# Attention, routed experts and a gated MLP on one core: other issue places and queues for the experts' weight matrices

## The chip, the core and the metric

The program runs on one core of a Trainium2 chip. TensorE multiplies, VectorE (DVE) and ScalarE (ACT) work element by element, GpSimd (POOL) does scatters, and SyncE (SP) issues most of the transfers. The metric is the device time of one execution in microseconds.

## What is computed

Three parts follow each other: windowed attention (4 x 576 rows, 8 heads of 64), a mixture of 8 experts in which each row goes to at most one expert, and an MLP with a gated activation.

```python
mask = (rel >= 0) & (rel < window)                  # window = 64
attn = exp(scores - max) / sum ; x = attn @ v       # 2304 rows of 512
do_compute = (x @ w_skip) > 0                       # the other rows pass through
e_idx = np.argmax(xc @ w_gate, axis=1)
h = np.maximum(xc[mask] @ w1[e], 0.0)               # w1[e]: 512 x 1024
y[mask] = gate_w[mask, None] * (h @ w2[e])          # w2[e]: 1024 x 512
out[do_compute] = xc + y
h = x @ w_in ; g = h * clip(h + 3, 0, 6) / 6 ; return g @ w_out
```

Everything is float32. Each expert has two matrices, w1 and w2, of 2 MB each, so 4 MB an expert.

## The kernel before, in words

**Attention** runs over 18 tiles of 128 rows. While it runs, GpSimd scatters the finished rows of a tile, sorted by expert, to `x_rows` in device memory (`scatter`). The scatters of the first nine tiles count on `s_scatw`, the others on `s_scat`.

**Experts.** After the routing table `tbl` is known, every engine walks over the experts in the same order (`expert_tiles`), in tiles of 64 rows with both halves of a row side by side. For a tile TensorE multiplies w1 with the turned rows (`xeT`, line 984), turns the rows of the next tile (`transpose_x`, line 955, which waits for their transfer `xin`), and multiplies `hT` with w2 (line 996). It waits for w1 ahead of an expert's first tile (`wait_w1`) and for w2 ahead of line 996 (`wait_w2`). SyncE loads the rows of one tile ahead (`load_rows`, line 540); it may do so when the rows before have been turned and VectorE has copied them (`s_xet`, `s_xmid`).

**Weights.** There are three pairs of buffers; expert e uses pair `e % 3` (`load_w1`, line 320; `load_w2`, line 323). Pair 2 lies in the memory that holds the attention's rows `xall` until all scatters have landed. SyncE issues the first expert's matrices at the end of its attention program, waits for the first nine scatters, issues the rows of the first tile and then the second expert's matrices. ScalarE issues the third expert's matrices after the first tile, and after the last tile of expert e (it waits for `s_y`) those of expert e + 3, which go into the pair that expert e has just left.

**MLP.** It loads six tiles of 128 rows (`xn`, `x_first`), then runs in rounds whose matrices SyncE loads two rounds ahead.

The order within a queue is the order of the code; nothing plans it. The numbers of experts below count the program's order, from 0.

Of the kernel before, what the change touches and what calls it, by code (L numbers as in the profile page):

```python
# [5 lines left out]
def attention_moe_mlp_kernel(nc, q, k, v, moe_w_skip, moe_w_gate, moe_w1, moe_w2,  # L6
# [16 lines left out]
    DM = H * D  # L23
    N = B * S
    NE, _, F = moe_w1.shape
    F2 = moe2_w_in.shape[1]
    P = 128
    W = 64
    KH = 2 * W
    NT = N // P  # L30
# [30 lines left out]
    with ctx:  # L61
# [3 lines left out]
        def sem(name):  # L65
            return ctx.enter_context(nc.semaphore(name))
# [175 lines left out]
        s_scat = sem("s_scat")  # L242
# [11 lines left out]
        s_wp1 = [sem(f"s_wp1_{i}") for i in range(3)]  # L254
        s_wp2 = [sem(f"s_wp2_{i}") for i in range(3)]
# [44 lines left out]
        LEAD, NTW = NE // 2, 9  # L300
# [13 lines left out]
        def fixed(eng):  # L314


            eng.sem_inc(s_step, 1)

        def load_w1(eng, e, signal):
            eng.dma_start(w1s[e % 3][:, :, :], moe_w1[SEQ[e]].rearrange("(c p) f -> p c f", p=P)).then_inc(signal, 16)  # L320

        def load_w2(eng, e, signal):
            eng.dma_start(w2s[e % 3][:, :, :], moe_w2[SEQ[e]].rearrange("(c p) f -> p c f", p=P)).then_inc(signal, 16)
# [130 lines left out]
        def expert_tiles(eng, bounds):  # L454

            first, end, ahead = bounds
            for e in range(NE):
                yield e, first, end
                first, end = end, ahead
                ahead = tile_bound(eng, e + 3) if e + 3 <= NE else None  # L460
# [48 lines left out]
        def _(sp):  # L509
# [22 lines left out]
                    load_qk(n)  # L532
                load_v(T)
            load_w1(sp, 0, s_wp1[0])
            load_w2(sp, 0, s_wp2[0])

            def load_rows(row):

                for h in range(2):
                    sp.dma_start(xin[h * ET:(h + 1) * ET, :], x_rows[row, h * HW:(h + 1) * HW]).then_inc(s_xin, 16)  # L540
# [22 lines left out]
            sp.wait_ge(s_ready, later)  # L563
            fixed(sp)
            load_rows(slice(R0, R0 + ET))
            load_w1(sp, 1, s_wp1[1])
            load_w2(sp, 1, s_wp2[1])
            sp.wait_ge(s_tbl, 1)
            for e, first, end in expert_tiles(sp, first_bounds(sp)):
                base = R0 + e * R  # L570
# [544 lines left out]
        def _(sc):  # L1115
# [86 lines left out]
            def w_high(it):  # L1202
                sc.wait_ge(s_wir[it % 2], 48 * (it // 2 + 1))
                if it >= 2:
                    sc.wait_ge(s_m, made(it - 1, 0 if plain(it - 1) else 1) - 1)
                sc.copy(w_hi[it % 2][:, 0:3, :, :].rearrange("p w c m -> p (w c m)"),
                        wir[it % 2][:, 1:4, :, :].rearrange("p w c m -> p (w c m)")).then_inc(s_whi, 1)

            def w_rest_high(it):
                if plain(it):  # L1210
                    sc.copy(w_hi[it % 2][:, 3, :, :], wir[it % 2][:, 0, :, :]).then_inc(s_whi, 1)
                else:
                    sc.wait_ge(s_ws, 4 * summed_before(it) + 4)
                    sc.copy(w_hi[it % 2][:, 3:7, :, :].rearrange("p w c m -> p (w c m)"),
                            wcm[:, :, :, :].rearrange("p w c m -> p (w c m)")).then_inc(s_whi, 1)

            def o_high(it):
                sc.wait_ge(s_wor[it % 2], 16 * (it // 2 + 1))
                if it >= 2:
                    sc.wait_ge(s_l2, l2_before(it - 1))  # L1220
                    if (it - 2) % FP == FP - 1:
                        sc.wait_ge(s_sum, MT * ((it - 2) // FP + 1))
                sc.copy(o_hi[it % 2][:, :, :].rearrange("p u n -> p (u n)"),
                        wor[it % 2][:, :, :].rearrange("p u n -> p (u n)")).then_inc(s_ohi, 1)
# [6 lines left out]
            def tile_of_expert(g):  # L1231

                for m in range(FC // 2):
                    sc.wait_ge(s_h, g * (FC // 2) + m + 1)
                    sc.activation(hT[:, 2 * m:2 * m + 2, :], bank[m % 4][:, 0:2 * ET].rearrange("p (f s) -> p f s", f=2),  # L1235
                                  ACT.Relu).then_inc(s_hc, 1)
                sc.wait_ge(s_xet, g + 2 + XT0)
                take_xe()

            for e, first, end in expert_tiles(sc, bounds):  # L1240
                if e == 0:
                    tile_of_expert(0)
                    sc.wait_ge(s_scat, 16 * (NT - NTW))
                    load_w1(sc, 2, s_wp1[2])
                    load_w2(sc, 2, s_wp2[2])
                    first = 1
                with sc.Fori(0, end - first) as t:
                    tile_of_expert(first + t)
                if e == 4:
                    w_high(0)  # L1250
                    w_rest_high(0)
                elif e == 5:
                    o_high(0)
                elif e == 6:
                    w_high(1)
                    w_rest_high(1)
                if e + 3 < NE:
                    sc.wait_ge(s_y, end)
                    fixed(sc)
                    load_w1(sc, e + 3, s_wp1[e % 3])  # L1260
                    load_w2(sc, e + 3, s_wp2[e % 3])


            def take_x(G, i):
# [597 lines left out]
```

## Time and profile before

| what | value |
|---|---|
| median of 3 runs | 660.19 us (660.16 to 670.58) |
| profiled execution | 659.19 us, its span 657.6 us |
| attention, until the first line 984 | 0 to 119.1 us |
| experts | 119.1 to 263.1 us |
| MLP | 263.1 to 657.6 us |
| TensorE busy | 627.4 us (95%) |
| mean granted clock of TensorE | 0.99 of full speed |

The experts' tiles, by the issues of ScalarE and the chain of waits:

| expert | 0 | 1 | 2 | 3 | 4 | 5 | 6 | 7 |
|---|---|---|---|---|---|---|---|---|
| tiles | 5 | 1 | 2 | 3 | 2 | 2 | 1 | 1 |
| last tile ends, us | 168.5 | 176.2 | 192.5 | 215.6 | 231.8 | 247.7 | 255.4 | 263.1 |

Times of the trace count from the start of its span. "The first tile" is that of expert 0. The chain of waits follows the work back from the last instruction; where it names a transfer, the engine behind it had nothing else to do. The DMA issues are in the program's order on each queue; the time to landing is from the issue to the last byte.

### The profile page before, as it was taken

How to read it: one execution, taken by the hardware profiler on the slowest of the kernel's cores; microseconds unless marked ns; L12 is line 12 of the kernel's file. 1: busy time of each engine (PE TensorE's matmuls, PEld its weight loads, DVE VectorE, ACT ScalarE, POOL GpSimd, SP SyncE). 2: the span in 40 equal slices, each digit the busy share in tenths (PEclk: the TensorE clock that was granted, in tenths of full speed). 3: DMA queues.
4: the chain of work that ended last, by engine and by line, in shares of the span. 5: the costliest groups of instructions: out<-in, count | busy, mean ns of one | idle time of the engine just before them, and what ended most of it. 6: DMA issues, size and time to landing. Idle time of an engine off the chain costs nothing.

```text
span 657.6 us, 17120 instructions
## 1 busy us (share of the span) xinstructions
PE 627.4 (95%) x6454; PEld 547.2 (83%) x6454; DVE 396.9 (60%) x1067; ACT 320.9 (49%) x674; POOL 90.9 (14%) x160
## 2 busy tenths in 40 slices
PE   7799996499999999999999999999999999999998
PEld 6688875478778787988888898888888988988986
DVE  2688887211111123687777678877776888777753
ACT  3798886011111222755555557555544575444433
POOL 4423454321111111100000003100000030000000
PEclk9999999789999999999999999999999999999999
DMA  9877849991797996322222224322222233222102
GB/s 162 171 170 166 196 117 380 365 325 41 244 381 266 311 336 205 93 64 81 81 80 65 65 64 147 128 80 81 81 64 65 65 130 95 65 64 66 33 0 97
DMA packets 114131, 93.56 MB, mean 142 GB/s; under 512 B 62892, under 2 KB 90032, under 8 KB 114064
## 3 DMA queue, kind: packets, MB, share of 16 engines
q1 hardware_dynamic: 97696, 56.10, 31.0%
q10 hardware_dynamic: 12720, 25.58, 11.1%
q0 software_dynamic: 3648, 11.00, 4.4%
q8 instruction: 41, 0.67, 0.4%
q14 instruction: 26, 0.21, 0.1%
HBM read 80.08 MB, written 12.97 MB: 142 GB/s over the span
## 4 chain that ended last, share of the span: by engine, by line
PE 84%; DMA 7%; DVE 5%; issue 1%; ACT 1%; SPq 1%; DVEq 0%
PE bank L1083 31%; PE av L1025 28%; PE av L996 7%; PE bank L984 7%; DMA xin<-x_rows 6%; PE av L841 3%; DVE sm L1450 2%; PE bank L797 2%; PE bank L857 2%; PE bank L782 2%; PE av L955 1%; DVE xall L1463 1%; PE av L1012 1%; PE bank L887 1%; DMA qraw<-in_q 1%
## 5 line engine op out<-in xcount | busy, mean ns | idle before, releaser
L1083 PE MATMUL bank<-o_hi,g_lo 128*128 128x512 f32 x288 | 114.1, 396 | 0.0
L1083 PE MATMUL bank<-o_hi,g_hi 128*128 128x512 f32 x288 | 113.9, 395 | 0.0
L1083 PE MATMUL bank<-o_lo,g_hi 128*128 128x512 f32 x288 | 113.5, 394 | 0.0
L1025 PE MATMUL av<-xc_hi,w_hi 128*128 128x384 f32 x344 | 89.5, 341 | 0.0
L1025 PE MATMUL av<-xc_hi,w_lo 128*128 128x384 f32 x344 | 88.3, 337 | 0.0
L1025 PE MATMUL av<-xc_lo,w_hi 128*128 128x384 f32 x344 | 88.2, 337 | 0.0
L1749 DVE TENSOR_TENSOR g_lo<-act,g_hi 128x384 fp32r<-128x384 f32 x96 | 53.4, 556 | 43.6 <-ACT g_hi L1318 40.4
L1318 ACT CAST g_hi<-act 128x384 fp32r<-128x384 f32 x96 | 49.4, 515 | 51.4 <-DVE act L1742 49.4
L1025 PEld LDWEIGHTS av<-xc_hi,w_hi 128*128 128x128 f32 x344 | 63.0, 188 | 13.2 <-DVE act L1742 0.9
L1308 ACT ACTIVATE rel<-hq,half 128x384 f32<-128x384 f32 x60 | 37.0, 617 | 70.4 <-DVE hq L1735 70.4
L1235 ACT ACTIVATE hT<-bank 128x128 f32<-128x128 f32 x68 | 18.3, 277 | 104.0 <-PE bank L984 104.0
L984 PEld LDWEIGHTS bank<-xeT,w1s 128*64 128x64 f32 x2176 | 66.5, 138 | 2.5 <-issue 0.2
L984 PE MATMUL bank<-xeT,w1s 128*64 128x64 f32 x2176 | 66.6, 222 | 0.0
L1083 PEld LDWEIGHTS bank<-o_hi,g_lo 128*128 128x128 f32 x288 | 54.1, 188 | 12.9
L996 PE MATMUL av<-w2s,hT 128*64 128x256 f32 x544 | 64.4, 391 | 0.0
L1025 PEld LDWEIGHTS av<-xc_lo,w_hi 128*128 128x128 f32 x344 | 62.6, 188 | 0.0
L1025 PEld LDWEIGHTS av<-xc_hi,w_lo 128*128 128x128 f32 x344 | 62.4, 188 | 0.0
L1083 PEld LDWEIGHTS bank<-o_lo,g_hi 128*128 128x128 f32 x288 | 54.3, 189 | 6.5
L1083 PEld LDWEIGHTS bank<-o_hi,g_hi 128*128 128x128 f32 x288 | 54.1, 188 | 6.2
L996 PEld LDWEIGHTS av<-w2s,hT 128*64 128x64 f32 x544 | 38.7, 140 | 21.0 <-issue 4.7
L1128 ACT ACTIVATE pr<-sm,mx 128x128 f32<-128x128 f32 x144 | 45.7, 395 | 2.3 <-DVE mx L1450 2.3
L1742 DVE SCALAR_TENSOR_TENSOR act<-rel,hq 128x384 f32<-128x384 f32 x60 | 33.5, 558 | 16.7 <-ACT rel L1308 15.1
(182 smaller groups left out, 912.1 us busy)
## 6 DMA issues: line engine op xcount, KB each, us to landing
w1s<-in_moe_w ACTq DMA_DIRECT2D x6, 2048.0 KB, 10.2
w2s<-in_moe_w ACTq DMA_DIRECT2D x6, 2048.0 KB, 17.4
wor<-in_moe_w_out SPq DMA_DIRECT2D x24, 512.0 KB, 3.7
wir<-in_moe_w_in SPq DMA_DIRECT2D x24, 256.0 KB, 4.2
wir<-in_moe_w_in SPq DMA_DIRECT2D x48, 128.0 KB, 4.1
qraw<-in_q SPq DMA_DIRECT2D x36, 128.0 KB, 3.4
vnow<-in_v SPq DMA_DIRECT2D x36, 128.0 KB, 3.4
kraw<-in_k SPq DMA_DIRECT2D x34, 128.0 KB, 3.6
```

The lines of the kernel that those rows point to most:

```text
L782: last = pe.transpose(dst[:, pi * P:(pi + 1) * P], src[:, 2 * pi:2 * pi + 2, :].rearrange("p h d -> p (h d)"), ident[:, :])
L841: last = pe.matmul(av[x * W:(x + 1) * W, h // HP, at0:at0 + VW], prT[T % 2][:, h, x * W:(x + 1) * W], (vnow if x else vprev)[:, T % 3, h, ...
L984: last = pe.matmul(bank[m % 4][x * W:(x + 1) * W, (f % 2) * ET:(f % 2 + 1) * ET], w1s[e % 3][:, c, cols:cols + W], xeT[:, c % 2, c // 2, : ...
L996: last = pe.matmul(bank[6][x * ET:(x + 1) * ET, 0:DH], hT[:, f, :], w2s[e % 3][:, f, x * DH:(x + 1) * DH], start=(f == 0), stop=(f == FC - 1))
L1025: last = pe.matmul(into[:, 0:GN], a[it % 2][:, W_AT[w], c, :], b[:, X_AT[x], c, :], start=(n == 0 and fresh), stop=(n == 3 * XQ * len(pair ...
L1083: last = pe.matmul(bank[tile][:, :], a[c][:, i * P:(i + 1) * P], b[it % 2][:, units(it)[c], :], start=(p == 0 and c in (0, 2) and n == 0), ...
L1128: last = sc.activation(pr[T % 2][:, h, :], sm[:, h, :], ACT.Exp, scale=-1.0, bias=mx[T % 2][:, h:h + 1])
L1235: sc.activation(hT[:, 2 * m:2 * m + 2, :], bank[m % 4][:, 0:2 * ET].rearrange("p (f s) -> p f s", f=2), ACT.Relu).then_inc(s_hc, 1)
L1308: sc.activation(rel[n % 2][:, :], quarter(it, c), ACT.Relu, scale=1.0 / 6.0, bias=half[:, :]).then_inc(s_rel, 1)
L1318: sc.copy(g_hi[c][:, :], act[n % 2][:, :]).then_inc(s_ghi, 1)
L1742: dve.scalar_tensor_tensor(out=act[n % 2][:, :], in0=rel[n % 2][:, :], scalar=1.0, in1=quarter(it, c), op0=ALU.min, op1=ALU.mult).then_inc ...
L1749: dve.tensor_tensor(g_lo[c][:, :], act[n % 2][:, :], g_hi[c][:, :].bitcast(fp32), ALU.subtract).then_inc(s_glo, 1)
```

## The change

Where the matrices are issued changes; their number and the arithmetic do not.

- SyncE issues only w1 of expert 0 in its attention program. w2 of expert 0 is issued after the rows of the first tile, and w1 of expert 1 behind it.
- w2 of expert 1 goes to ScalarE, after the first tile.
- After the last tile of expert e ScalarE issues the matrices of expert e + 2, not e + 3. The first of these waits for the last scatters too.

```diff
--- before.py
+++ after.py
@@ -532,7 +532,6 @@
                     load_qk(n)
                 load_v(T)
             load_w1(sp, 0, s_wp1[0])
-            load_w2(sp, 0, s_wp2[0])
 
             def load_rows(row):
 
@@ -563,8 +562,8 @@
             sp.wait_ge(s_ready, later)
             fixed(sp)
             load_rows(slice(R0, R0 + ET))
+            load_w2(sp, 0, s_wp2[0])
             load_w1(sp, 1, s_wp1[1])
-            load_w2(sp, 1, s_wp2[1])
             sp.wait_ge(s_tbl, 1)
             for e, first, end in expert_tiles(sp, first_bounds(sp)):
                 base = R0 + e * R
@@ -1240,9 +1239,7 @@
             for e, first, end in expert_tiles(sc, bounds):
                 if e == 0:
                     tile_of_expert(0)
-                    sc.wait_ge(s_scat, 16 * (NT - NTW))
-                    load_w1(sc, 2, s_wp1[2])
-                    load_w2(sc, 2, s_wp2[2])
+                    load_w2(sc, 1, s_wp2[1])
                     first = 1
                 with sc.Fori(0, end - first) as t:
                     tile_of_expert(first + t)
@@ -1254,11 +1251,13 @@
                 elif e == 6:
                     w_high(1)
                     w_rest_high(1)
-                if e + 3 < NE:
+                if e + 2 < NE:
+                    if e == 0:
+                        sc.wait_ge(s_scat, 16 * (NT - NTW))
                     sc.wait_ge(s_y, end)
                     fixed(sc)
-                    load_w1(sc, e + 3, s_wp1[e % 3])
-                    load_w2(sc, e + 3, s_wp2[e % 3])
+                    load_w1(sc, e + 2, s_wp1[(e + 2) % 3])
+                    load_w2(sc, e + 2, s_wp2[(e + 2) % 3])
 
 
             def take_x(G, i):
```

On SyncE, from the end of its attention program on, before (`w1s_49` and `w2s_50` are pair 0, `w1s_51` and `w2s_52` pair 1, `w1s_97` and `w2s_98` pair 2):

```order
L320 DMA w1s_49<-in_moe_w 128x4x1024
L323 DMA w2s_50<-in_moe_w 128x8x512
L561 TENSOR_LOAD whole [waits s_whole]
L561 ISA x2
L540 DMA xin<-x_rows 64x260 [waits s_scatw,s_ready]
L540 DMA xin<-x_rows 64x260
L320 DMA w1s_51<-in_moe_w 128x4x1024
L323 DMA w2s_52<-in_moe_w 128x8x512
```

and now:

```order
L320 DMA w1s_49<-in_moe_w 128x4x1024
L560 TENSOR_LOAD whole [waits s_whole]
L560 ISA x2
L539 DMA xin<-x_rows 64x260 [waits s_scatw,s_ready]
L539 DMA xin<-x_rows 64x260
L323 DMA w2s_50<-in_moe_w 128x8x512
L320 DMA w1s_51<-in_moe_w 128x4x1024
```

The matrix w2 of expert 0 has moved behind the wait for the scatters and the rows, and the last of the four has left this queue.

On ScalarE, around the first tile and behind expert 0's last tile, before:

```order
L1235 ACTIVATE hT<-bank 128x128 [waits s_h] x4
L1200 COPY xeT<-av 128x256 [waits s_xet]
L320 DMA w1s_97<-in_moe_w 128x4x1024 [waits s_scat]
L323 DMA w2s_98<-in_moe_w 128x8x512
```

```order
L1200 COPY xeT<-av 128x256 [waits s_xet]
L1247 ISA
L1247 COMPARE_AND_BRANCH
L320 DMA w1s_49<-in_moe_w 128x4x1024 [waits s_y]
L323 DMA w2s_50<-in_moe_w 128x8x512
```

and now:

```order
L1234 ACTIVATE hT<-bank 128x128 [waits s_h] x4
L1199 COPY xeT<-av 128x256 [waits s_xet]
L323 DMA w2s_52<-in_moe_w 128x8x512
```

```order
L1199 COPY xeT<-av 128x256 [waits s_xet]
L1244 ISA
L1244 COMPARE_AND_BRANCH
L320 DMA w1s_97<-in_moe_w 128x4x1024 [waits s_scat,s_y]
L323 DMA w2s_98<-in_moe_w 128x8x512
```

After the first tile one matrix is issued where there were two. Behind expert 0 it is now pair 2 (expert 2), where it was pair 0 (expert 3).

On ScalarE behind the last tile of expert 5, before:

```order
L1200 COPY xeT<-av 128x256 [waits s_xet]
L1247 ISA
L1247 COMPARE_AND_BRANCH
L1223 CAST o_hi_91<-wor_89 128x1024 [waits s_wor0]
L448 TENSOR_LOAD tbl
L448 ISA x2
```

and now:

```order
L1199 COPY xeT<-av 128x256 [waits s_xet]
L1244 ISA
L1244 COMPARE_AND_BRANCH
L1222 CAST o_hi_91<-wor_89 128x1024 [waits s_wor0]
L320 DMA w1s_51<-in_moe_w 128x4x1024 [waits s_y]
L323 DMA w2s_52<-in_moe_w 128x8x512
L448 TENSOR_LOAD tbl
L448 ISA x2
```

Here the last expert's matrices are issued, which before were issued behind expert 4.

## Rows read from the trace of the kernel before

**Rows 1.** The page: part 1's line of TensorE.

```profile
PE 627.4 (95%) x6454; PEld 547.2 (83%) x6454; DVE 396.9 (60%) x1067; ACT 320.9 (49%) x674; POOL 90.9 (14%) x160
```

**Rows 2.** Chain that ended last: start us, us, what.

```profile
118.93 12.51 DMA xin<-x_rows
132.17 5.55 PE av L996 x32
...
141.81 3.60 PE av L996 x32
```

**Rows 3.** Timeline of TensorE: start, length, line, operation [idle before, releaser].

```profile
119.11 3.95 PE L984 MATMUL bank<-xeT,w1s 128*64 128x64 f32 x128
...
131.48 0.69 PE L955 MATMUL av<-ident,xin 128*128 128x128 f32 x2 [8.42 <-DMA xin<-x_rows]
```

**Rows 4.** Windows: stretch, length, busy time of the engines, granted clock, DMA share, GB/s.

```profile
119.00:120.00 1.00, 1.00 (x31) 0.89 (x32) 0.09 (x1) 0.00 (x0) 0.85 (x1) 0.99 1.06 433
125.50:126.00 0.50, 0.00 (x0) 0.00 (x0) 0.00 (x0) 0.00 (x0) 0.00 (x0) 0.84 1.00 393
136.00:136.50 0.50, 0.50 (x8) 0.35 (x6) 0.00 (x0) 0.00 (x0) 0.00 (x0) 0.92 1.17 344
168.00:170.00 2.00, 2.00 (x63) 1.86 (x61) 0.48 (x1) 0.00 (x0) 0.00 (x0) 1.00 0.13 20
```

**Rows 5.** Waits of all engines, 132 to 266 us: waiter, releaser, us in total, times, longest.

```profile
PE av L955 <- DMA xin<-x_rows: 1.6, 4, 0.7
```

**Rows 6.** Timeline of SyncE's queue: start us, us, line, operation.

```profile
96.33 0.62 SPq L320 DMA_DIRECT2D w1s<-in_moe_w  x1
97.00 0.51 SPq L323 DMA_DIRECT2D w2s<-in_moe_w  x1
108.41 1.14 SPq L540 DMA_DIRECT2D xin<-x_rows  x2
109.59 0.60 SPq L320 DMA_DIRECT2D w1s<-in_moe_w  x1
110.24 0.65 SPq L323 DMA_DIRECT2D w2s<-in_moe_w  x1
```

**Rows 7.** Issue to landing, the w2s transfer of 97.0.

```profile
DMA to landing us min/median/max: 17.0/17.0/17.0
```

**Rows 8.** Issue to landing, the w2s transfer of 110.2.

```profile
DMA to landing us min/median/max: 20.9/20.9/20.9
```

**Rows 9.** Timeline of GpSimd's queue at the ninth scatter.

```profile
101.31 0.97 POOL L687 DMA_INDIRECT x_rows<-xall,pos  x1 [0.30 <-issue]
```

**Rows 10.** Waits of SyncE's queue, 96 to 135 us.

```profile
SPq L317 <- DMA x_rows<-xall,pos: 9.9, 1, 9.9
```

**Rows 11.** Issue to landing, the scatter of 90.6.

```profile
DMA to landing us min/median/max: 3.6/3.6/3.6
```

**Rows 12.** Timeline of ScalarE's queue (its weight issues).

```profile
169.08 1.10 ACTq L323 DMA_DIRECT2D w2s<-in_moe_w  x1
...
176.37 0.38 ACTq L320 DMA_DIRECT2D w1s<-in_moe_w  x1
176.77 0.84 ACTq L323 DMA_DIRECT2D w2s<-in_moe_w  x1
...
232.30 0.91 ACTq L323 DMA_DIRECT2D w2s<-in_moe_w  x1
```

**Rows 13.** Issue to landing, the w2s transfer of 169.1.

```profile
DMA to landing us min/median/max: 16.0/16.0/16.0
```

**Rows 14.** Issue to landing, the w2s transfer of 232.3.

```profile
DMA to landing us min/median/max: 17.7/17.7/17.7
```

**Rows 15.** Issue to landing, the w2s transfer of 176.8.

```profile
DMA to landing us min/median/max: 20.3/20.3/20.3
```

**Rows 16.** Chain that ended last, 240 to 268 us.

```profile
247.68 3.73 PE bank L984 x128
```

**Rows 17.** Timeline of SyncE's queue, 250 to 262 us.

```profile
253.07 1.44 SPq L607 DMA_DIRECT2D xn<-x_rows  x3
```

## The prediction, made before the changed kernel ran

> **What bounds the kernel now.** I read the page first: TensorE is busy 627.4 of 657.6 us [rows 1], so almost nothing but its idle time, or a slower clock, can move the end. The chain of waits then shows where it idles. It has one long piece that is not work, 12.51 us of the transfer `xin` [rows 2], and the timeline of TensorE shows what that costs: the first layer of the first tile ends at 119.11 + 3.95 = 123.06, and the rows of the second tile come only in time for 131.48, after 8.42 us of idle [rows 3]. The windows add a second price: the granted clock leaves full speed (2.4 GHz) for 1.2 GHz between 125.5 and 126 (mean 0.84 there, so at 125.84, 2.8 us into the idle time) and comes back between 136 and 136.5 [rows 4]. So the second layer of the first tile takes 5.55 us where that of the next takes 3.60 [rows 2]: 1.95 us more. After that TensorE waits for rows 1.6 us in all until 266 us [rows 5], and for a weight matrix never. The experts' part is thus 17 tiles of 7.70 us (from 141.81 back to the first layer's start, 132.17 + 5.55 = 137.72, is 4.09, and the second layer is 3.60) plus that one hole.
>
> Why the rows are late stands in SyncE's timeline. They are issued up to 118.93 [rows 2], behind four matrices [rows 6]. The second of these lands at 97.00 + 17.0 = 114.0 [rows 7], the fourth at 110.24 + 20.9 = 131.1 [rows 8], and the rows follow at 131.4: on this queue they come in order.
>
> **The change, part by part.** The arithmetic is the same; three things happen.
>
> *1. One matrix less ahead of the rows.* w1 of expert 0 stays at 96.33. w2 of expert 0 now waits behind the ninth scatter, as the second expert's w1 did. Behind that wait are queued the first rows, two matrices, and the second rows. The scatter is issued at 101.31 [rows 9], and SyncE's wait for it, 9.9 us [rows 10], ends in the issue at 108.41 [rows 6]. With lighter traffic a scatter lands 3.6 us after its issue [rows 11], so the first rows are issued at 105 at the earliest and 108.4 at the latest. I take 107, near the late half, because w1 of expert 0 still fills the engines until about 114.0 less the 6.0 to 8.5 us that one matrix takes (half of 12.0, below, and half of 131.1 - 114.0), that is 105.5 to 108. The new pair is then issued 1.2 us behind the rows, at 108.2, and flows 1.5 us later, at 109.7 (when a pair is issued behind the tile that ends at 168.5, the stretch 168 to 170 moves only 20 GB/s [rows 4]; the 1.5 us is an estimate from that). Before, the pair ahead of the second rows began at 114.0. That is 4.3 us earlier, but the scatters that shared the engines with the tail of the second matrix now share them with the new pair; I take 3.0 us. Bounds: 1.5 (issue at 108.4 and the same sharing) and 6.6 (issue at 105, nothing lost). So the hole shrinks from 8.4 to 5.4 us. It is still longer than 2.8 us, so the clock still falls and the 1.95 us stay. w2 of expert 0 is first in its pair and lands by about 118, before line 996 needs it at 128. w2 of expert 1, now on ScalarE at about 129, has four tiles of 7.70 us as cover. What is late next: the third tile's rows, which also wait for GpSimd; they are needed only some 9 us (5.55 + 3.6) after the second's, and rows under such load kept TensorE waiting 0.7 us at most [rows 5]. **Term: -3.0 us.**
>
> *2. The third expert's matrices.* Before, they were issued at 132, with four tiles ahead. Now ScalarE issues them after expert 0's last tile, so they have expert 1 as cover, and that is one tile. The same place shows what a pair takes from idle engines: w2 is issued at 169.08, 0.55 us after the tile's end, and lands 16.0 us later [rows 12, 13]; other pairs took 17.7 us [rows 14]. TensorE needs this w2 one tile and one first layer after the end, at 7.70 + 4.09 = 11.8 us, and has it at 16.55 to 18.25. That is a wait of 4.75 to 6.45 us, in two parts (w1, then w2). It hides the row wait of up to 0.7 us that stood there [rows 5]. **Term: +4.5 us.** Each part is about 2 to 3 us, next to the 2.8 us after which the clock fell; I count nothing for the clock here, and up to 3.9 in the range.
>
> The next ones are covered. Expert 3's pair is issued behind expert 1 at +7.7 and is through the queue 12.0 us after the one ahead (176.77 + 20.3 = 197.1, less 169.08 + 16.0 = 185.1 [rows 12, 13, 15]), at +28.5 from expert 0's end; it is needed at +31.9. Experts 4, 5 and 6 have three, two and two tiles as cover: for two tiles w2 is needed at 15.4 + 4.1 = 19.5 us and lands by 18.2. ScalarE's issues themselves cost nothing new, since `hT` of the next tile was behind such an issue before.
>
> *3. The last expert's matrices.* Before, they were issued behind expert 4 (232.30 [rows 12]) and had three tiles. Now they are issued behind expert 5, at 247.68 [rows 16], and expert 6 is one tile. So w2 is again needed 11.8 us after that. It is worse placed than in part 2. The queue still holds the pair of expert 6 until about 2.2 us after expert 5's end (18.2 us after its own issue, expert 5 taking 15.9). And 5.4 us after that end SyncE begins to issue the MLP's first six tiles of rows (253.07 [rows 17]), 1.6 MB, and 1 MB of the MLP's matrices, on the same engines. Lower bound: the 16.5 us of an idle start, a wait of 4.7. Upper: a pair in 10.9 us (4.2 MB at 385 GB/s, between the 393 and 344 of [rows 4]) behind 2.2, and all of the other 2.6 MB and the rows ahead of it, 22 us, a wait of 10.4. Between them I take equal shares of the two queues, since SyncE's rows kept landing while ScalarE's pairs were in flight, with 1.6 us of wait in all [rows 5], and the pairs were not much longer for it: w2 then comes at about 20 us, a wait of 8. **Term: +8.0 us.** Here one part of the wait is over 4 us, so the clock falls once more and the second layer costs **+1.95 us**, as in [rows 2]. The MLP's own rows have this wait as cover.
>
> Sum: -3.0 + 4.5 + 8.0 + 2.0 = **+11.5 us**. The profiled execution took 659.19, so the changed kernel takes **670.7 us**. The median before is 660.19, 1.0 above the profiled execution, so that is 1.6% slower than the median.
>
> On the sharing, the Trainium skill bears ("DMA: Bandwidth & Descriptors", section "Queues, rings and completion order"): each DMA engine goes round the queues that hold work, a packet at a time. By that rule the term would be 8 to 8.6 us, and were ScalarE's pair served first, near 5. The trace agrees as far as it goes: rows landed during pairs of the other queue and not behind them.
>
> **The rivals.**
>
> *The clock falls in every gap, and the queue is full at the end* (slower by over 2%). The place is expert 2: if its two waits are longer than the 2.8 us seen, or close together enough to be felt, each costs 1.95 us; with a wait of 5.5 there and 9.5 at the end, the start giving 2: -2 + 5.5 + 3.9 + 9.5 + 2 = +18.9, 678 us. It decides from 14.2 us on (673.4). For it: 18.2 us for three of the pairs and an idle time on the edge. Against: two parts of about 2.5 us with 4 us of work between. 0.25.
>
> *The pairs land sooner than before*, as nothing else is in flight behind expert 0. The highest stretch shows 433 GB/s [rows 4]; at that rate 4.2 MB take 9.7 us, and with the 1.5 us ahead expert 2's w2 is there at 11.7, no wait. The last pair would cost some 3, no fall of the clock, and the start gives 3 to 5: 658 us. Against: the cleanest pair took 16.5 us, not 11. 0.1. The Trainium skill has a rule that goes this way ("DMA: Bandwidth & Descriptors", section "Anatomy of one DMA"): about 2 us and the bytes at 436 GB/s, given for GpSimd's path, which makes an estimate of 11.6 us for a pair and next to no wait at expert 2, about 659 us in all. The trace does not agree, with 16.5 us.
>
> *The hole at the start closes.* If the first rows go out at 105 and the scatters take less, it shrinks by over 5.6 us, the clock stays up, and the start gives 8 to 10.4; then -9 + 4.5 + 8 + 2 = +5.5, 664.7 us. It needs 4.2 MB and nine scatters to land by 125.8. 0.08.
>
> *Faster by over 2%*, under 647: the whole hole is 10.4 us, so even with no late matrix at all it isn't reached. 0.01.
>
> The forecast has 0.56 and lies between 663 and 675 by itself.
>
> **How the numbers follow.** 2% of the median, 13.2 us, is about what a measurement of this kernel tells from no change. The range of 660 to 677 leaves out half of the case of early pairs and the upper half of the case of every gap. Faster 0.01; slower by over 2% the clock's rival and a little of the forecast's own upper end, 0.27; within 2% the rest, 0.72.
>
> **What would show it.** Profile of the changed kernel: first rows issued near 107, line 955 of the second tile waiting 5 to 6 us instead of 8.4, the layer behind it still 5.5 us. TensorE waiting for w1 and then w2 at the third and at the last expert, 2 to 3 us each at the former and together 8 at the latter, and a granted clock of half in the last expert's second layer. No wait for weights at experts 3 to 6. The forecast is wrong if pairs land within 12 us of their issue, if the wait at the start goes below 2.8 us, or if line 955 of the third tile waits.

## The result, and the profile after it

The changed kernel takes 673.2 us (median of four runs, 670.0 to 677.6), the kernel before 660.6 beside it. The ratio is 1.0208, 95% interval [1.0159, 1.0256]: slower, and about as much as the 2% line. (Ratios and intervals here and below go by the undisturbed runs of each kernel, so they can differ a little from the quotient of the medians.) The forecast was 670.7 us with a range of 660 to 677. The profiled execution took 673.46 us with a span of 671.8 (before: 657.6), so the spans differ by 14.2 us, and the two traces can be laid over each other.

TensorE's own rows after the change, expert by expert; the bracket is the idle time ahead of a group and what ended it (line 983 is an expert's first layer, 995 its second, 954 the turning of the next tile's rows):

```profile
118.56 3.95 PE L983 MATMUL bank<-xeT,w1s 128*64 128x64 f32 x128
130.84 0.69 PE L954 MATMUL av<-ident,xin 128*128 128x128 f32 x2 [8.33 <-DMA xin<-x_rows]
```

```profile
178.02 3.95 PE L983 MATMUL bank<-xeT,w1s 128*64 128x64 f32 x128 [2.46 <-DMA w1s<-in_moe_w]
181.90 0.44 PE L954 MATMUL av<-ident,xin 128*128 128x128 f32 x2
183.84 3.67 PE L995 MATMUL av<-w2s,hT 128*64 128x256 f32 x32 [1.50 <-DMA w2s<-in_moe_w]
```

```profile
255.31 3.67 PE L995 MATMUL av<-w2s,hT 128*64 128x256 f32 x32
262.12 5.28 PE L983 MATMUL bank<-xeT,w1s 128*64 128x64 f32 x128 [3.13 <-DMA w1s<-in_moe_w]
267.32 0.44 PE L954 MATMUL av<-ident,xin 128*128 128x128 f32 x2
271.83 5.45 PE L995 MATMUL av<-w2s,hT 128*64 128x256 f32 x32 [4.07 <-DMA w2s<-in_moe_w]
```

The first fence answers to [rows 3]: the hole is 8.33 us, where it was 8.42. The second shows waits for expert 2's two matrices, 2.46 and 1.50 us, and a second layer at its usual 3.67. The third shows expert 7: 3.13 us for w1, a first layer of 5.28 us where 3.95 is usual, 4.07 us for w2, and a second layer of 5.45.

ScalarE's weight issues, which answer to [rows 12], and the time from w2's issue to its landing for the one at 251.8:

```profile
167.98 0.39 ACTq L320 DMA_DIRECT2D w1s<-in_moe_w  x1
...
175.68 0.38 ACTq L320 DMA_DIRECT2D w1s<-in_moe_w  x1
...
195.34 0.38 ACTq L320 DMA_DIRECT2D w1s<-in_moe_w  x1
...
218.60 0.44 ACTq L320 DMA_DIRECT2D w1s<-in_moe_w  x1
...
235.74 0.38 ACTq L320 DMA_DIRECT2D w1s<-in_moe_w  x1
...
251.41 0.39 ACTq L320 DMA_DIRECT2D w1s<-in_moe_w  x1
251.83 0.53 ACTq L323 DMA_DIRECT2D w2s<-in_moe_w  x1
```

```profile
DMA to landing us min/median/max: 19.9/19.9/19.9
```

Each of these stands right behind an expert's last tile, so they are marks on the way. Against the kernel before, whose marks are 168.67, 176.37, 192.63, 215.74, 231.89 and (by the chain) 247.68:

| place | after less before, us | step |
|---|---|---|
| first tile, second layer begins (131.53, 132.17) | -0.6 | -0.6, of which 0.5 is an earlier end of attention (118.56, 119.11) |
| end of expert 0 | -0.7 | 0 |
| end of expert 2 | +2.7 | +3.4, expert 2's waits less the row waits they hide |
| end of expert 3 | +2.9 | +0.1 |
| end of expert 4 | +3.9 | +1.0, a longer wait for rows |
| last tile, second layer begins (271.83, 259.48) | +12.4 | +8.7 (20.5 from expert 5's end, 251.31 by the chain, less the 11.8 of one tile and a first layer), -0.2 at expert 5 |
| MLP begins (277.29, 263.08) | +14.2 | +1.85, the slower second layer |
| end | +14.2 | 0 |

### The profile page after: what moved, and what is told of

The parts are those of the page before. It is cut to its first block, busy times and chain, and to the rows that moved or that the text cites. A ratio compares the mean times of both kernels' runs of the same rounds, so it can differ in the third digit from the quotient of the medians.

```text
span 671.8 us, 17121 instructions
## 1 busy us (share of the span) xinstructions
PE 629.9 (94%) x6454; PEld 550.4 (82%) x6454; DVE 396.4 (59%) x1067; ACT 320.7 (48%) x674; POOL 91.1 (14%) x160
## 4 chain that ended last, share of the span: by engine, by line
PE 80%; DMA 11%; DVE 5%; issue 1%; ACT 1%; SPq 1%; ACTq 0%; DVEq 0%
PE bank L1082 30%; PE av L1024 27%; PE av L995 7%; DMA w2s<-in_moe_w 5%; PE bank L983 5%; DMA xin<-x_rows 5%; PE av L840 3%; PE bank L856 2%; PE bank L796 2%; DVE sm L1449 2%; PE bank L781 1%; DVE xall L1462 1%; PE av L954 1%; PE av L1011 1%; PE bank L886 1%
## 5 line engine op out<-in xcount | busy, mean ns | idle before, releaser
L995 PE MATMUL av<-w2s,hT 128*64 128x256 f32 x544 | 66.2, 398 | 5.6 <-DMA w2s<-in_moe_w 5.6
L995 PEld LDWEIGHTS av<-w2s,hT 128*64 128x64 f32 x544 | 41.5, 143 | 25.7 <-issue 10.1
```

Source lines behind the costliest of these rows:

```text
L995: last = pe.matmul(bank[6][x * ET:(x + 1) * ET, 0:DH], hT[:, f, :], w2s[e % 3][:, f, x * DH:(x + 1) * DH], start=(f == 0), stop=(f == FC - 1))
```

## The experiments

Each kernel's time is compared with that of the kernel before, run beside it on the same chip.

**e1 and e2: the two halves of the change.** e1 has SyncE's part and w2 of expert 1 on ScalarE, with all later pairs issued as before:

```diff
             load_w1(sp, 0, s_wp1[0])
-            load_w2(sp, 0, s_wp2[0])
...
+            load_w2(sp, 0, s_wp2[0])
             load_w1(sp, 1, s_wp1[1])
-            load_w2(sp, 1, s_wp2[1])
...
                     tile_of_expert(0)
+                    load_w2(sc, 1, s_wp2[1])
                     sc.wait_ge(s_scat, 16 * (NT - NTW))
```

> Only SyncE's part of the change (w2 of expert 0 behind the first rows, w2 of expert 1 on ScalarE after the first tile); all later pairs are issued as before. Theory A (the queue that ran empty and the slow start of the pair eat the matrix that was taken away): the second tile's rows still come some 8 us late, TensorE idles 8 to 8.5 us there, and the time is within 1 us of before. Theory B (my forecast's first term): the idle time is 5.4 us and the kernel 3 us faster than before.

Measured: 1.0009 [0.9973, 1.0044], the same as before (the medians of all runs are 662.8 and 659.5 us). The interval reaches down to 1.8 us faster, so the 3.0 us of the forecast lie outside it. Its profile has the hole unchanged:

```profile
129.74 0.69 PE L954 MATMUL av<-ident,xin 128*128 128x128 f32 x2 [8.34 <-DMA xin<-x_rows]
```

e2 is the other half: SyncE's four matrices as before, ScalarE with nothing after the first tile and `e + 2` behind expert e.

```diff
-                    sc.wait_ge(s_scat, 16 * (NT - NTW))
-                    load_w1(sc, 2, s_wp1[2])
-                    load_w2(sc, 2, s_wp2[2])
...
-                if e + 3 < NE:
+                if e + 2 < NE:
```

> SyncE's start as before; ScalarE issues nothing after the first tile and then the matrices of expert e + 2 behind expert e, as in the change. Theory A: all of the loss is here, 14 us over before: waits of 2 to 3 and 1 to 2 us at expert 2, and 3, 4 and the slower clock at expert 7. Theory B: with the start's 3 us missing it would be 17 us over before.

Measured: 1.0221 [1.0188, 1.0255], 673.8 us against 659.5. So all of the loss is in the later issues and the start gives nothing, as theory A had it. Its profile has waits of 1.32 and 2.52 us at expert 2 and of 2.59 and 5.31 us at expert 7.

**e3: three matrices ahead of the rows, without a pause.** From the kernel before, only w2 of expert 1 moves:

```diff
             load_w1(sp, 1, s_wp1[1])
-            load_w2(sp, 1, s_wp2[1])
...
                     tile_of_expert(0)
+                    load_w2(sc, 1, s_wp2[1])
                     sc.wait_ge(s_scat, 16 * (NT - NTW))
```

> The kernel before, except that w2 of expert 1 is issued by ScalarE after the first tile, ahead of expert 2's pair; so three matrices without a pause stand ahead of the second tile's rows. Theory A (what stands in the queue ahead of the rows sets the hole, if the queue never runs empty): the rows come 8.5 us (half of the 17.1 us that the pair took) earlier, at about 123, TensorE idles under 1 us, the clock stays up, and the kernel is 8 to 10 us faster. Theory C (the rows wait for something else, such as the copy of the rows before): the hole stays over 5 us.

Measured: 0.9991 [0.9967, 1.0015]. The time says the same as e1, and the profile says something else:

```profile
116.73 4.59 PE L983 MATMUL bank<-xeT,w1s 128*64 128x64 f32 x128
121.30 0.44 PE L954 MATMUL av<-ident,xin 128*128 128x128 f32 x2
...
134.99 0.69 PE L954 MATMUL av<-ident,xin 128*128 128x128 f32 x2 [5.91 <-DMA xin<-x_rows]
135.61 5.16 PE L995 MATMUL av<-w2s,hT 128*64 128x256 f32 x32
```

The second tile's rows are there at once (121.30, no wait): the 8.4 us hole is gone. With the same three matrices ahead of these rows, e1 had it in full. But the third tile's rows now leave TensorE idle for 5.91 us, and the clock falls there in turn (5.16 us for the second layer). By the chain of waits they are issued only at 125.98, behind GpSimd's release, which comes behind its padding and its reads of the table, and then travel for 8.3 us beside ScalarE's matrices. Theory A was right about the queue and wrong about the time; what theory C of e4 says of the third tile came true here already.

**e4: both matrices of expert 1 on ScalarE.**

```diff
-            load_w1(sp, 1, s_wp1[1])
-            load_w2(sp, 1, s_wp2[1])
...
                     tile_of_expert(0)
+                    load_w1(sc, 1, s_wp1[1])
+                    load_w2(sc, 1, s_wp2[1])
                     sc.wait_ge(s_scat, 16 * (NT - NTW))
```

> The kernel before, except that both matrices of expert 1 are issued by ScalarE after the first tile; only expert 0's pair stands ahead of the rows. Theory A: the hole of 8.4 us and the 1.95 us of clock both go, 10 us faster, no better than with one matrix moved. Theory C: the third tile's rows, which wait for GpSimd's release near 130 us, become the next wait, of 2 to 5 us, and the gain is 5 to 8 us.

Measured: 0.9931 [0.9903, 0.9958], 4.3 us faster by the medians: nearer to theory C, and a little under its 5 to 8. Again the second tile doesn't wait and the third does, 5.98 us. ScalarE's issues show a second price of the move:

```profile
123.12 0.38 ACTq L320 DMA_DIRECT2D w1s<-in_moe_w  x1
123.53 0.53 ACTq L323 DMA_DIRECT2D w2s<-in_moe_w  x1
124.10 0.59 ACTq L320 DMA_DIRECT2D w1s<-in_moe_w  x1
124.72 9.36 ACTq L323 DMA_DIRECT2D w2s<-in_moe_w  x1
134.31 0.79 ACT L1233 ACTIVATE hT<-bank 128x128 f32<-128x128 f32 x4 [10.82 <-issue]
```

The third matrix in a row is issued in 0.59 us, the fourth holds ScalarE for 9.36 us, and `hT` waits behind it (10.82 us idle).

**e5: the MLP's rows held back.** In the changed kernel SyncE waits for w2 of expert 7 ahead of the MLP's first rows.

```diff
+            wait_w2(sp, 7)
             sp.wait_ge(s_yst, before_first * 16 + YS0)
```

> The changed kernel, but SyncE holds the MLP's first six tiles of rows until w2 of the last expert has landed. Read from its profile: the time from w2's issue to its landing, 19.9 us in the changed kernel. Theory A (the other queue's 2.6 MB share the engines, as my third term has it): it falls to 16 to 17 us and TensorE's two waits at expert 7 from 7.2 to about 4 us. Theory D (what delays it is the pair of expert 6 still in its own queue): it stays within 1 us of 19.9. The total is no measure, since the MLP's rows are then late in turn.

Measured from issue to landing of w2, where the changed kernel had 19.9:

```profile
DMA to landing us min/median/max: 14.9/14.9/14.9
```

So the MLP's transfers on the other queue cost this matrix 5.0 us, and the pair of expert 6 ahead of it next to nothing (expert 2's w2, with no pair ahead of it, took 15.3 in the changed kernel). This is theory A, by one profile. The wait for w2 is gone, that for w1 is 2.22 us, and the clock fell there all the same:

```profile
263.48 5.40 PE L984 MATMUL bank<-xeT,w1s 128*64 128x64 f32 x128 [2.22 <-DMA w1s<-in_moe_w]
```

The one run took 671.1 us; the MLP's rows were late in turn.

**e6: TensorE kept busy in expert 7's gaps.** `turns(n)` issues n matmuls of 128x256 on data of no use.

```diff
+                if e == 7:
+                    turns(24)
                 wait_w1(pe, e)
...
+                    if e == 7:
+                        turns(32)
                     wait_w2(pe, e)
```

> The changed kernel, with 24 matmuls of 128x256 on data of no use ahead of TensorE's wait for w1 of expert 7 and 32 ahead of its wait for w2, about 2.6 and 3.5 us, which fit into the waits of 3.1 and 4.1 us. Theory A (the slower clock is a cost of its own, on top of the waits): the clock stays at full speed, the last expert's layers take 3.95 and 3.7 us instead of 5.28 and 5.45, and the kernel is 3.1 us faster than the changed one (ratio to before about 1.016). Theory B (the matrices land when they land, and work put into the gap costs as much as it saves): no change.

Measured: 1.0219 [1.0171, 1.0267] against the changed kernel's 1.0208, which can't tell 3 us from none. The trace can:

```profile
255.99 3.14 PE L965 MATMUL bank<-warm 128*128 128x256 f32 x24
259.06 3.95 PE L989 MATMUL bank<-xeT,w1s 128*64 128x64 f32 x128
...
263.14 4.07 PE L965 MATMUL bank<-warm 128*128 128x256 f32 x32
268.52 3.68 PE L1003 MATMUL av<-w2s,hT 128*64 128x256 f32 x32 [1.31 <-DMA w2s<-in_moe_w]
```

The clock stays up and both layers take their usual time. From ScalarE's mark behind expert 5 to the MLP it is 23.7 us (248.49 to 272.20) instead of 25.9 (251.41 to 277.29). Of these 2.2 us, 1.8 are the second layer's and 0.4 come from w2, which took 19.5 us to land instead of 19.9; A had 3.1. The slower first layer costs nothing, since w2 lands when it lands: a first layer at full speed only lengthens the wait behind it. So A is half right.

**e7: the last pair directly behind expert 6's,** both issued behind expert 4, as a part of the changed kernel.

```diff
-                if e + 2 < NE:
+                if e + 2 < NE and e != 5:
...
+                    if e == 4:
+                        load_w1(sc, 7, s_wp1[1])
+                        load_w2(sc, 7, s_wp2[1])
```

> The changed kernel, but the last expert's pair is issued behind expert 4, directly behind expert 6's, as before the change. Theory A (terms by place): no wait at expert 7, full clock there, 10.6 us faster than the changed kernel, so about 3.6 us over before (ratio 1.005). Theory B (two pairs in a row crowd out the rows): part of it comes back as waits for rows at experts 5 and 6.

Measured: 1.0199 [1.0156, 1.0243], none of the 10.6 us. The waits at expert 7 are gone, but the issues take their place:

```profile
238.74 0.38 ACTq L320 DMA_DIRECT2D w1s<-in_moe_w  x1
239.15 0.53 ACTq L323 DMA_DIRECT2D w2s<-in_moe_w  x1
239.71 4.59 ACTq L320 DMA_DIRECT2D w1s<-in_moe_w  x1
244.33 3.73 ACTq L323 DMA_DIRECT2D w2s<-in_moe_w  x1
248.82 0.78 ACT L1234 ACTIVATE hT<-bank 128x128 f32<-128x128 f32 x4 [12.37 <-issue]
```

```profile
249.15 5.74 PE L995 MATMUL av<-w2s,hT 128*64 128x256 f32 x32 [5.37 <-ACT hT L1234]
```

The third matrix in a row takes 4.59 us to issue, the fourth 3.73. In e4 the third took 0.59; here w2 of expert 5, issued at 222.52, was still on its way until 240.3. `hT` of expert 5's first tile is late by these issues, TensorE idles 5.37 us, and the clock falls (5.74). This is neither of the theories I gave; the rows were not what suffered.

**e8: expert 2's pair after the first tile, as before,** in the changed kernel.

```diff
                     load_w2(sc, 1, s_wp2[1])
+                    sc.wait_ge(s_scat, 16 * (NT - NTW))
+                    load_w1(sc, 2, s_wp1[2])
+                    load_w2(sc, 2, s_wp2[2])
...
-                if e + 2 < NE:
+                if 0 < e and e + 2 < NE:
```

> The changed kernel, but expert 2's pair is issued by ScalarE after the first tile, behind w2 of expert 1, as before the change. Theory A: the waits of 2.5 and 1.5 us at expert 2 go, 4 us less than the changed kernel (ratio about 1.015). Theory E (TensorE also waits there for its own instructions, as in the kernel with the start alone, where it stood 3.5 us with both matrices landed): the gap moves into the middle of the first layer and only 0 to 1 us is won.

Measured: 1.0156 [1.0114, 1.0199]. Against the changed kernel's ratio that is 3.4 us less (4 forecast), but the two intervals overlap, so the time alone does not show it. The profile does: it has no wait at expert 2 at all, and from the first layer at the start to the MLP it takes 155.5 us (118.69 to 274.16) where the changed kernel took 158.7 (118.56 to 277.22); 0.9 of these 3.2 us are a shorter hole at the start (7.47). Nor is there a gap in the middle of expert 2's first layer, so theory A holds for this term.

**e9: the last pair one tile behind expert 6's.**

```diff
+                if e == 5:
+                    tile_of_expert(first)
+                    load_w1(sc, 7, s_wp1[1])
+                    load_w2(sc, 7, s_wp2[1])
+                    first = first + 1
...
-                if e + 2 < NE:
+                if e + 2 < NE and e != 5:
```

> The changed kernel, but the last expert's pair is issued after the first tile of expert 5, 7.7 us behind expert 6's pair, instead of directly behind it (which blocked ScalarE for 8.3 us) or behind expert 5. Theory A (terms by place): no blocked issue, no wait for a weight at expert 7, the MLP's rows find free engines; 10.6 us faster than the changed kernel, 3.6 us over before (ratio 1.005). Theory F (a second pair in flight always blocks ScalarE): the issue takes over 3 us again and hT comes late, and little is won.

Measured: 1.0186 [1.0153, 1.0219], 1.5 us less than the changed kernel, which is no difference within the intervals, and not 10.6. The issues still block (5.04 us for w2), and w2 is still 4.62 us late:

```profile
235.35 0.38 ACTq L320 DMA_DIRECT2D w1s<-in_moe_w  x1
235.76 0.97 ACTq L323 DMA_DIRECT2D w2s<-in_moe_w  x1
...
239.60 1.55 ACTq L320 DMA_DIRECT2D w1s<-in_moe_w  x1
241.18 5.04 ACTq L323 DMA_DIRECT2D w2s<-in_moe_w  x1
```

```profile
259.13 3.97 PE L983 MATMUL bank<-xeT,w1s 128*64 128x64 f32 x128 [0.56 <-DMA w1s<-in_moe_w]
...
268.08 6.71 PE L995 MATMUL av<-w2s,hT 128*64 128x256 f32 x32 [4.62 <-DMA w2s<-in_moe_w]
```

ScalarE reaches that place 3.8 us behind the pair before, since it is through with a tile after its first layer. And where the last pair is issued seems to matter less than that expert 6's now goes out only at 235: between 235.35 and 268.08 the DMA engines moved 11.67 MB, 8.42 of them on ScalarE's queue, which is the two pairs, and after the first 4 us they moved 363 to 401 GB/s in every 4 us. So the last matrix came when all that stood ahead of it had been moved. Before the change expert 6's pair went out at 215.7. Issuing that pair earlier, with the rest as in e9, was not tried.

**f1 and f2: a version that is faster.** From the kernel before: nothing behind the first rows on SyncE, expert 1's pair after the second tile, expert 2's after the third.

```diff
-            load_w1(sp, 1, s_wp1[1])
-            load_w2(sp, 1, s_wp2[1])
...
                     tile_of_expert(0)
+                    tile_of_expert(1)
+                    load_w1(sc, 1, s_wp1[1])
+                    load_w2(sc, 1, s_wp2[1])
+                    tile_of_expert(2)
                     sc.wait_ge(s_scat, 16 * (NT - NTW))
                     load_w1(sc, 2, s_wp1[2])
                     load_w2(sc, 2, s_wp2[2])
-                    first = 1
+                    first = 3
```

> The kernel before, with nothing behind the first rows on SyncE; ScalarE issues expert 1's pair after the second tile and expert 2's after the third (this relies on expert 0 having three tiles or more; it has five), later pairs as before. Theory A (the hole is made by bytes queued ahead of rows and by issues that block ScalarE): no wait at the second tile, one of at most 1 to 2 us at the third, which still waits for GpSimd's release near 125, no blocked issue, clock up: 8 to 10 us faster than before (ratio 0.986). Theory C (GpSimd's release decides): a wait of 3 us or more stays at the third tile and the gain is 5 us or less.

Measured: 0.9904 [0.9862, 0.9946], 651.4 us against 658.4, faster than the kernel before and the changed one. That is 6 to 7 us where theory A had 8 to 10. The profiled execution was the longest of the nine, 660.8 us; it shows where the hole went:

```profile
125.14 0.44 PE L953 MATMUL av<-ident,xin 128*128 128x128 f32 x2 [0.77 <-DMA xin<-x_rows]
...
133.30 0.44 PE L953 MATMUL av<-ident,xin 128*128 128x128 f32 x2 [0.40 <-DMA xin<-x_rows]
...
142.81 0.44 PE L953 MATMUL av<-ident,xin 128*128 128x128 f32 x2 [1.73 <-DMA xin<-x_rows]
143.49 5.36 PE L994 MATMUL av<-w2s,hT 128*64 128x256 f32 x32 [0.24 <-DVE yo L1687]
```

0.77, 0.40 and 1.73 us of waits for rows instead of 8.42. No issue blocks. But the clock fell here too, behind the 1.73 us (granted 0.51 from 145 to 147), and the second layer took 5.36 us. In this one execution the part from the first layer to the MLP took 144.2 us (120.42 to 264.66), no less than the 143.9 before (119.11 to 263.02): the slower layer and a gap of 3.21 us at expert 2, of which more below, ate the gain. So that closing the hole is what made the other runs faster is argued and not read. f1 and e4 (0.9931 [0.9903, 0.9958]) are not told apart by their intervals either.

f2 lets GpSimd release the rows ahead of its reads:

```diff
-            bounds = first_bounds(pool)
-            later_pads = pad_rows(pool, range(2, NE))
             pool.wait_ge(s_scat, 16 * (NT - NTW))
             pool.wait_ge(s_pad0, 16 * 2)
             pool.wait_ge(s_yst, YS0)
             pool.sem_inc(s_ready, RD0)
+            bounds = first_bounds(pool)
+            later_pads = pad_rows(pool, range(2, NE))
```

> The kernel above, and GpSimd releases the rows before it reads the table and the six counts from memory, which took from 121 to 125 us. Theory A: the third tile's rows come before they are needed, another 0.5 to 1.5 us gone, 10 us faster than before (ratio 0.985). If the padding's landing bounds the release, it equals the kernel above.

Measured: 0.9968 [0.9936, 1.0000], no gain over f1 and probably less. In its profile the waits for the second and third tile's rows are gone, the fourth's still cost 1.69 us, and then TensorE waits 2.91 us for VectorE's `yo` ahead of the third tile's second layer, where f1 has 0.24. `yo` waits for GpSimd's scatter of the results before. That scatter stands behind the reads and the later padding in both kernels; but f1 does the reads while its first padding lands, and f2 waits for the landing (4.04 us) and does them after it. The scatter goes out 14.8 us after that padding begins (118.02 to 132.83), in f1 11.5 (122.98 to 134.51). That this is what f2 lost is read from one profile and was not tried.

## Why the prediction was right

The time (670.7 against 673.2), the sign and the places held; one of the four terms did not, and the total is as near as it is partly by luck. By the profiles the change cost 14.2 us where the sum had 11.5: the start missed by 2.4 to 3.0, a row wait of 1.0 had no term, the last expert cost 0.7 more, and the third expert cost 1.1 less. Step by step:

*The start, -3.0 us: failed.* Measured 0 (e1; in the table -0.6, of which 0.5 is no part of it). The first rows went out at 107.37, where I had put 107, and the matrices behind them at 108.56. What failed is the sentence that the new pair flows from 109.7 and that only some sharing with scatters is lost. The windows of the changed kernel:

```profile
104.00:106.00 2.00, 1.91 (x28) 1.45 (x24) 1.79 (x9) 1.61 (x6) 0.00 (x0) 1.00 0.79 313
106.00:108.00 2.00, 1.62 (x40) 1.34 (x42) 1.62 (x11) 1.54 (x3) 0.87 (x1) 1.00 0.02 8
108.00:110.00 2.00, 1.84 (x26) 1.13 (x25) 1.80 (x9) 0.61 (x3) 1.39 (x3) 1.00 0.51 170
110.00:112.00 2.00, 0.94 (x10) 0.34 (x9) 0.99 (x7) 0.85 (x2) 0.94 (x2) 0.87 0.94 150
112.00:114.00 2.00, 0.11 (x4) 0.08 (x4) 1.55 (x9) 0.22 (x1) 1.67 (x2) 0.50 0.86 244
114.00:116.00 2.00, 1.48 (x10) 1.42 (x11) 1.56 (x10) 0.37 (x1) 0.97 (x1) 0.50 1.05 406
```

After w1 of expert 0 (landed at 95.55 + 10.7 = 106.2) the engines stand empty from 106 to 108, and then need until 114 to come to speed, at 150 and 244 GB/s, where the kernel before moved 392 to 406 in these stretches. From 106 to 114 that is 1.14 MB instead of 3.20, so 2.06 MB less, and one matrix is 2.10 MB. The pair landed at 109.21 + 21.2 = 130.4, where the term of 3.0 us had meant 128 (131.1 before). The pause and the slow start cost what the matrix taken away would have saved; e3, without the pause, had the rows in time. Why the start was slow (the engines' share is 0.94 and 0.86, so they were occupied) was not tried.

*The third expert, +4.5: about right,* +3.4 (3.96 us of waits, less the row waits of [rows 5]), and the clock did not fall, as counted. That part was luck: in e9 and e7, which issue expert 2's pair at the same place, it fell there, behind 2.37 us of idle time and behind 2.44. e8 gives 3.4, by ratios whose intervals overlap.

```profile
177.52 5.50 PE L983 MATMUL bank<-xeT,w1s 128*64 128x64 f32 x128 [2.37 <-DMA w1s<-in_moe_w]
```

*The last expert, +8.0 and +1.95: right,* +8.7 and +1.85. TensorE had w2 20.5 us after expert 5's end, where equal shares had given 20. On the ground for it, the Trainium skill ("DMA: Bandwidth & Descriptors", section "Queues, rings and completion order") has the engines go round the queues that have work; e5 agrees, as 5.0 us of the 19.9 go when the other queue is empty. In one point my working was off: I held 16.5 us from the tile's end for the floor, and in e5 w2 landed 14.9 us after its issue, 15.5 after the tile's end.

*The cover of experts 3 to 6: right for the matrices,* none waited. I had not counted the row waits, which grew by 1 us at expert 4: TensorE waits there 1.66 us in one piece.

*The rivals.* Behind the start the clock fell at expert 7 alone, there before each of the two layers (granted 0.50 from 262 to 264 and from 272 to 274), and not at expert 2, so the case over 2% did not come by its mechanism in this trace; the measured ratio lies on its border all the same, and e9 and e7 show that its mechanism occurs. Pairs did not land within 12 us: 15.3 to 19.9 for w2, so neither of that rival's rates holds. The hole did not close.

*Where it had gone.* The change's own aim, a matrix less ahead of the rows, is worth about 8 us at that place (e3, f1). In the change a pause ate it, and in e3 the next wait did, the third tile's rows. The largest gain, 6 to 7 us, came with both the bytes and the blocking issues out of the way (f1); e4 with its blocked issue had 4.3, and the intervals do not part the two.

## What to carry to other kernels

Count a prefetch's cover in time, from the shortest stage that can stand behind it: two tiles (w2 needed after 19.5 us) hid a pair that took 16 to 18 us, and one tile (11.8 us) did not. Bytes issued later are not taken away, and where the last loads meet the next stage's, they pay for each other. When a transfer is taken out from ahead of a late one, look at whether the queue then runs empty, and find the wait that ends next before counting the gain. Look at how long the issues themselves take when several large loads are queued on an engine that also computes.

## What the runs showed of the hardware

- **ScalarE's queue took three of these matrices at once, and not four.** Issues of 2 MB took 0.4 to 1.7 us where a pair stood alone or 7.7 us behind another, and three in a row took no longer (0.38, 0.69 and 0.53 us in e1; 0.59 for the third in e4). The fourth in a row took 9.36 us (e4), and the fourth of e9, 5.8 us behind the first, 5.04. In e7, with w2 of expert 5 still on its way, the third took 4.59 us and the fourth 3.73; the fourth's issue ended at 248.06, and the first of the four had landed at 248.1. All work behind such an issue on that engine waits. The bound of about 6 MB is an estimate from these rows.
- **TensorE seems to wait for its own instructions at times when the DMA engines are full.** In e4 it stopped for 3.20 us after 91 matmuls of the first layer of expert 2, both matrices landed:

```profile
172.65 2.84 PE L982 MATMUL bank<-xeT,w1s 128*64 128x64 f32 x91
178.69 1.32 PE L982 MATMUL bank<-xeT,w1s 128*64 128x64 f32 x37 [3.20 <-issue]
```

```profile
q8 instruction: 1, 0.02, 3.5%
```

  The one packet of the instruction queue near there moved in 176 to 178, inside the gap. In e1, with a gap from 177.9 to 181.4 at the same matmul, it moved in 178 to 180; in f1, with a gap from 174.6 to 177.9, in 174 to 176; in the kernel before in 174 to 176 too, where TensorE came there only at 179, with no gap. The Trainium skill ("Runtime: NRT & Kernel Launch", section "Instruction fetch mechanics") says that instructions come in blocks of 16 KiB by DMA, and that a branch out of the loaded blocks forces such a fetch. The trace agrees with the block: the packet has 0.02 MB and moves in or ahead of the gap. That a branch is the reason is not shown, since the gap lies in the middle of a layer. Whether it explains the spread of single runs (e1: 654.8 to 667.7) was not tried.
- **The clock.** The length of the idle time alone does not tell whether the granted clock falls from 2.4 to 1.2 GHz. At expert 2 it held through 2.46 and 1.50 us with a first layer between (granted 1.00 from 174 to 184) and fell behind 2.37 us in e9 (first layer 5.50 us where 3.95 is usual). At expert 7 it fell behind 3.13 us in the changed kernel (5.28), 2.52 in e8 (5.50) and 2.22 in e5 (5.40), and held through 2.59 in e2 (3.95). In the kernel before it fell 2.8 us into the idle time, in f1 behind 1.73. What else decides is open.
